# Diagonal blocks of k k' written transpose-ready by ScalarE, one VectorE transpose instead of four

## The edit

ScalarE's one copy of a Gram product to KK becomes six: four of 32 partitions, which put the diagonal 32 x 32 blocks into the tile KD, where all four quadrants of partitions have the same columns and the head index runs fastest, and two that put the off-diagonal blocks, which TensorE reads in `cross_a`, into KO. VectorE then transposes KD to Nb in one operation over 128 partitions. The inversion has 65 operations instead of 68, and the plan of its fillers (`given`) is shortened to match.

```diff
@@ -23,7 +23,7 @@
 KCR = 4
 KR = 64 + D
 RING = 4
-INV = 68
+INV = 65
 FIRST_INV = 2
 
 
@@ -73,7 +73,10 @@
         kg = [cb(f"kg{i}", [128, 2 * NP * C]) for i in range(GB)]
         kc = [cb(f"kc{i}", [128, KQ + 2 * PW]) for i in range(KCR)]
         vn = [cb(f"vn{i}", [128, PW]) for i in range(2)]
-        KK = [cb(f"KK{i}", [128, NU, C]) for i in range(2)]
+
+
+        KD = [cb(f"KD{i}", [128, HC, NU]) for i in range(2)]
+        KO = [cb(f"KO{i}", [128, NU, HC]) for i in range(2)]
         MT = [cb(f"MT{i}", [128, NP, C]) for i in range(2)]
         XH = cb("XH", [128, NU, C])
         TH = cb("TH", [128, NU, HC])
@@ -270,7 +273,7 @@
                 for p in range(NP):
                     for a in (0, 64):
                         u = NP * (t % SL) + p
-                        m = e.matmul(R[a:a + HC, HC * p:HC * p + HC], KK[t // SL % 2][a + HC:a + C, u, 0:HC],
+                        m = e.matmul(R[a:a + HC, HC * p:HC * p + HC], KO[t // SL % 2][a + HC:a + C, u, :],
                                      XH[a + HC:a + C, u, HC:C], start=True, stop=True)
                 m.then_inc(f_mm, 1)
 
@@ -442,9 +445,15 @@
         def _(e):
             def gram_out(n, src):
                 e.wait_ge(gram_mm, n + 1)
-                j = n % GB
-                e.activation(KK[n // GB % 2][:, 2 * NP * j:2 * NP * (j + 1), :],
-                             src[:, :].rearrange("p (u c) -> p u c", c=C), ACT.Copy).then_inc(gram_sb, 1)
+                u, par = slice(2 * NP * (n % GB), 2 * NP * (n % GB + 1)), n // GB % 2
+                blocks = src[:, :].rearrange("p (u c) -> p u c", c=C)
+                for quad in range(4):
+                    a, c = 32 * quad, HC * (quad % 2)
+                    e.activation(KD[par][a:a + 32, :, u].rearrange("p j u -> p u j"), blocks[a:a + 32, :, c:c + HC],
+                                 ACT.Copy)
+                for a in (HC, C + HC):
+                    m = e.activation(KO[par][a:a + HC, u, :], blocks[a:a + HC, :, 0:HC], ACT.Copy)
+                m.then_inc(gram_sb, 1)
 
             def norm(g):
                 e.wait_ge(ss_rdy, g + 1)
@@ -585,20 +594,19 @@
                 if n == 0:
                     e.wait_ge(gram_sb, GB * (g + 1))
                     e.wait_ge(tb_zero, g + 1)
-                if n >= 4:
+                else:
                     e.wait_ge(inv_own, inv_done[0])
-                if n < 4:
-                    a, c = 32 * n, HC * (n % 2)
-                    m = e.transpose(nb[a:a + 32], KK[g % 2][a:a + 32, :, c:c + HC].rearrange("p u j -> p j u"))
-                elif n == 4:
+                if n == 0:
+                    m = e.transpose(nb, KD[g % 2][:, :, :])
+                elif n == 1:
                     m = e.scalar_tensor_tensor(nb, nb, -1.0, g3, ALU.mult, ALU.mult)
                 elif n == INV - 1:
                     m = e.tensor_tensor(tb, tb, g3, ALU.mult)
                 else:
-                    j = (n - 5) // 2
+                    j = (n - 2) // 2
                     w, lo = j + 1, j + 1
                     pr = prod[:, 0:(HC - lo) * w].rearrange("p (i c) -> p i c", c=w)
-                    if n % 2:
+                    if n % 2 == 0:
                         m = e.tensor_tensor(
                             pr, Nb[:, HC * j + lo:HC * j + HC].unsqueeze(2).to_broadcast([128, HC - lo, w]),
                             Tb[:, HC * j:HC * j + w].unsqueeze(1).to_broadcast([128, HC - lo, w]), ALU.mult)
@@ -615,7 +623,7 @@
                 return lo, hi, prod[:, first:first + (hi - lo) * (j + 1)].rearrange("p (i c) -> p i c", c=j + 1)
 
             def invert_first():
-                for n in range(5):
+                for n in range(2):
                     inv_step(0, n)
                 for j in range(HC - 1):
                     w = j + 1
@@ -771,7 +779,7 @@
             invert_out(1)
             for g in range(1, NG):
                 ahead, F0 = g + 1 < NG, NF * (g - 1)
-                given = (0, 0, 0, 1, 2, 0, 0, 0, 1, 0, 0, 0, 1)
+                given = (0, 0, 0, 1, 0, 0, 0, 0, 1)
                 inv = filler(g + 1, shares(9 * (SL - FIRST_INV) - 5, given)) if ahead else nothing
                 for s in range(SL):
                     t, last = SL * g + s, s == SL - 1
```

## The program it belongs to

```python
k_n = k / (np.linalg.norm(k, axis=-1, keepdims=True) + 1e-06)
for t in range(S):
    y[:, :, t] = np.einsum('bhd,bhde->bhe', q[:, :, t], state)
    v_old = np.einsum('bhde,bhd->bhe', state, kt)
    state = state + bt[:, :, :, None] * np.einsum('bhd,bhe->bhde', kt, vt - v_old)
...
g = np.where(pos, h, np.where(neg, 0.0, (h + beta) ** 2 / (4.0 * beta)))   # first MLP, h = x @ w_in
x = g @ w_out
...
g = h * np.clip(h + 3.0, 0.0, 6.0) / 6.0                                   # second MLP
return g @ w_out
```

## Baseline

| | |
|---|---|
| time, median of 3 runs | 1197.79 us (1197.49 to 1198.59) |
| profiled execution: its time, its span | 1199.86 us, 1198.0 us |
| busy in the span: PE, DVE, ACT, POOL | 1089.0, 903.0, 444.2, 287.9 us |
| start to the first chain, 15 to 57 us: PE, DVE, ACT busy | 11.21, 41.64, 4.66 us |
| first chain, 57 to 110 us: PE, DVE, ACT busy | 40.05, 46.64, 19.25 us |
| a stretch beside the first MLP, 230 to 350 us: PE, DVE, ACT busy | 108.89, 109.33, 47.11 us |
| MLPs alone, 720 to 1198 us: PE, DVE, ACT busy | 469.35, 274.43, 169.53 us |

### Its profile

The page is one execution under the profiler, slowest core; times in us unless marked ns, Lnnn a source line. Parts: engine busy times, 40 slices in busy tenths (PEclk is TensorE's granted clock), DMA queues, the critical chain, the costliest instruction groups (busy, mean ns, idle before and its releaser), DMA issues. The chain is left out here.

```text
span 1198.0 us, 22173 instructions
## 1 busy us (share of the span) xinstructions
PE 1089.0 (91%) x9424; PEld 858.1 (72%) x9424; DVE 903.0 (75%) x1512; ACT 444.2 (37%) x962; POOL 287.9 (24%) x194
## 2 busy tenths in 40 slices
PE   5069989898998899898989999999999999999998
PEld 5057766576666676676667776788888888888886
DVE  7989799979998899879996677998644444445443
ACT  3032433443443433343334445454332323332322
POOL 2521322323323322243223334445200000000000
PEclk7555999999999989899999999999999999999999
DMA  6014212412242222222222213233000000000000
GB/s 251 0 54 160 80 61 96 164 51 77 92 150 74 85 84 85 105 88 84 90 77 85 97 54 94 91 95 103 27 27 1 27 1 27 1 27 1 27 1 26
DMA packets 29922, 84.46 MB, mean 70 GB/s; under 512 B 4096, under 2 KB 4224, under 8 KB 29824
## 3 DMA queue, kind: packets, MB, share of 16 engines
q1 hardware_dynamic: 29824, 83.05, 20.5%
HBM read 78.32 MB, written 4.72 MB: 69 GB/s over the span
## 5 line engine op out<-in xcount | busy, mean ns | idle before, releaser
L837 POOL TENSOR_TENSOR wlo<-wraw,whi 128x768 fp32r<-128x768 f32 x82 | 158.0, 1927 | 413.5 <-ACT whi L494 413.5
L1007 DVE SCALAR_TENSOR_TENSOR gf<-ua,ub 128x512 f32<-128x512 f32 x96 | 68.1, 709 | 179.7 <-ACT ub L964 179.7
L347 PE MATMUL ybank<-ghi,whi 128*128 128x512 f32 x240 | 110.4, 460 | 28.6 <-DVE ghi L711 28.3
L931 PE MATMUL ybank<-ghi,whi 128*128 128x512 f32 x336 | 131.1, 390 | 2.0 <-DVE ghi L1010 2.0
L932 PE MATMUL ybank<-ghi,wlo 128*128 128x512 f32 x336 | 130.8, 389 | 0.0
L1012 DVE TENSOR_TENSOR glo<-gf,ghi 128x512 fp32r<-128x512 f32 x112 | 109.8, 981 | 3.9
L333 PE MATMUL hbank<-xhi,whi 128*128 128x512 f32 x240 | 106.2, 442 | 0.9 <-DVE xlo L697 0.9
L498 ACT ACTIVATE ua<-hbank 128x512 f32<-128x512 f32 x80 | 47.2, 590 | 142.0 <-PE hbank L335 142.0
L348 PE MATMUL ybank<-ghi,wlo 128*128 128x512 f32 x240 | 97.8, 408 | 0.0
L334 PE MATMUL hbank<-xlo,whi 128*128 128x512 f32 x240 | 97.3, 405 | 0.0
L335 PE MATMUL hbank<-xhi,wlo 128*128 128x512 f32 x240 | 97.0, 404 | 0.0
(11 more groups left out here) (156 smaller groups left out, 2397.0 us busy)
## 6 DMA issues: line engine op xcount, KB each, us to landing
wraw<-w_mlp SPq DMA_DIRECT2D x112, 384.0 KB, 3.0
kc<-chain_in SPq DMA_DIRECT2D x48, 448.0 KB, 4.1
kblk<-k_block SPq DMA_DIRECT2D x6, 768.0 KB, 7.0
out_t<-x SPq DMA_DIRECT2D x6, 768.0 KB, 3.2
kg<-gram_in SPq DMA_DIRECT2D x16, 256.0 KB, 5.0
x<-gram_in SPq DMA_DIRECT2D x2, 768.0 KB, 6.0
x<-chain_in SPq DMA_DIRECT2D x1, 1024.0 KB, 13.8
x<-gram_in SPq DMA_DIRECT2D x1, 512.0 KB, 11.6
```

Source lines behind the costliest of these rows:

```text
L347: e.matmul(ybank[k][:, :], wh[:, c], ghi[F % 2][:, :], start=f == 0, stop=False)
L837: e.tensor_tensor(wlo[L % RING][:, :], wraw[L % 2][:, :], whi[L % RING][:, :].bitcast(fp32), ALU.subtract).then_inc(wlo_sb, 1)
L931: e.matmul(ybank[k][:, :], whi[f][:, c], ghi[f % 4][:, :], start=f == 0, stop=False)
```

## Expected

Beside the first MLP, VectorE and TensorE were both taken as about 90% busy, with VectorE setting the pace in the transpose step. The sum was 1197.8 - 22 - 4 - 1 + 10 = 1180.8 us, predicted as 1181, range 1169 to 1193 us.

## Measured

Change in run time: +2.1%.

The changed kernel took 1222.45 us (median of 4 runs, 1221.04 to 1225.27) against 1198.19 us before: 1.0211 times the time before, 95% interval 1.0198 to 1.0225. It is slower by 24 us, where 17 us less was forecast.

A forecast was written before the change was run, and what follows sets the result against it.

The forecast's parts named there:

- VectorE sets the pace in the step that holds the transposes: Rounds beside the first MLP: this step takes 19.49 us against 13.01 us for a last-round step without inversion.
- the four rounds beside the MLP: Rounds running the recurrence beside the first MLP: removing three transposes each was counted as 4 x 5.5 = 22 us saved.
- Under the first chain: Inversion under the first chain, where VectorE is busy 46.6 of 53 us: 4 us saved.
- At the start: Start of the kernel: a 5.9 us gain, mostly eaten by longer copies ahead of the transpose, counted as 1 us.
- The remaining transpose costs what a transpose of 128 partitions cost: VectorE, each round: the one transpose kept costs the same, so 3 x 1.97 = 5.9 us is saved.
- A copy of 256 columns is bounded by 0.386 us: ScalarE's Gram copies: six take 2.3 us together against 0.598 us for one, 1.7 us more per product, 6.9 per round.
- One and a half of a round's four copies land on the path, 10 us in all: First two steps of a round: 1.5 of four longer copies delay the kernel, 2.5 us per round, 10 us in all.
- The clock: TensorE's clock: the forecast's sum has no term for it.
- The strongest case for slower: All four longer copies land each round, 27.6 us against 22 us from transposes, nothing elsewhere: 1203 us; slower given chance 0.07.

## Review

### Why the prediction was wrong

The main cause: the six copies per Gram product cost 59.4 us, where the forecast counted 10 us (and some 5 us at the start, which it set against the gain there), while the single transpose brought 35.1 us, where it counted 27 (32 with those 5). With ScalarE's one copy put back and the single transpose kept, on blocks that are not rearranged, the kernel took 1163.09 us; with the six copies 1222.45 us; before the change 1198.19 us. The gain was real, and the price on the other engine was larger.

A round is eight steps of the recurrence, and in four of the rounds ScalarE copies the next round's Gram products in steps 0 and 1. The profiled executions with six copies and with one are 57.5 us apart (1219.3 and 1161.8 us). Steps 0 and 1 of the four rounds hold 49.7 us of this: 31.8 us stayed when spare matmuls kept TensorE's clock up while it waited for ScalarE, and 17.9 us, the price of the slow clock, went. Another 7.0 us lie ahead of the first chain of steps.

- **VectorE sets the pace in the step that holds the transposes: right.** That step fell by 4.1 us, from 19.49 to 15.36, and TensorE is now busy for all of it; the later steps of the same round gave 0.65 us more. The term was 22 us in the four rounds beside the MLP; with ScalarE's copy put back those rounds won 24 us by the trace (22.4 us outside steps 0 and 1, and 1.3 us in these). Under the first chain 4 us were counted and 6.8 measured with the one copy. At the start 1 us was counted and 1.1 measured with the six copies, but 8.1 with the one copy, since the six hold the first transpose back by 7.7 us.
- **The remaining transpose costs what a transpose of 128 partitions cost: too high.** It took 1.24 us against 1.93, because the new layout lets it read a row from end to end. With the layout turned round, so that the copies write runs of 32 elements and the transpose reads with a stride, it took 2.01 us. The stride had not gone: it had moved to ScalarE, which bears it 4 times per Gram product and 16 times per round.
- **A copy of 256 columns is bounded by 0.386 us: wrong, and this is the first failed step.** That row was of a copy that writes runs. Into the new tile, with 128 bytes from one element to the next, the same 256 columns took 0.608 us, while the two copies into runs took 0.376. So a Gram product cost 2.59 us more, not 1.7. Writing runs instead, with all six copies kept, brought the kernel from 1222.45 to 1200.28 us. That kernel has both lengths as the forecast priced them (copies 0.375 us for 0.386, transpose 2.01 us for 1.93) and still misses its 1180.8 us by 19 us, so the length of the copies explains 22 us of the miss of 42 us, and the next two steps the greater part of the rest. The Trainium skill, page "ScalarE: Activation LUTs", section "What ACT_TABLE_LOAD costs", gives 186 ns and 0.833 ns per column for an operation with immediate scale and bias, from which 0.40 us is an estimate for 256 columns: the copies into runs agree with it (0.376), the strided ones do not (0.608). The page "SBUF — State Buffer" of the Trainium skill, section "Door 1: The DMA port swizzle", says that accesses which change to another 16-byte line each time pay for it; the 0.608 us agrees with that in kind.
- **One and a half of a round's four copies land on the path, 10 us in all: wrong, the second failed step.** All four did. Before the change TensorE waited for no copy of a Gram product; after it, in one round, it waited 2.24 us for the PSUM bank Q before the masked products of step 0, 2.55 us for the copy Us, which stands behind the six copies on ScalarE, 2.15 us before the transposes of step 1, and 1.61 us before the masked products of step 2: 8.6 us of the 10.3 us by which the copies of four Gram products grew. Where the copies write runs, and so have the length of the forecast, steps 0 and 1 of the four rounds still lost 25.9 us, the slow clock included, where it counted 10. ScalarE was idle for more than half of those steps before, which says nothing of who waits behind a given copy. Moving the copies of one of the four Gram products behind Us took the time to 1214.0 us, and a wait of 2.2 us for the next copy, Yt, came in place of the wait for Us.
- **The clock stood in the sum at nothing, without a reason: the third failed step.** Behind the gaps TensorE's granted clock fell from 1.00 to 0.83 and 0.91 in steps 0 and 1, matmuls of 512 columns starting 0.43 us apart instead of 0.23. That this costs, and is not just a sign of the waits, was shown by filling the gaps with spare matmuls that fit them: the clock stayed at 1.00 and the kernel took 1203.19 us, 19.3 us less than without them. In the trace 3.7 to 6.3 us of this fell in steps 0 and 1 of each of the four rounds. The page "TensorE: Matmul & The Clock Gate" of the Trainium skill, section "Part 1: The HAM clock gate", says that the clock depends on how busy the array has lately been; the trace and this run agree.

The strongest case for slower in the forecast was 1203 us: all four copies landing, at 1.7 us each. It had the right waits and lacked the stride and the clock. The 22 us of the stride and the 19 us of the clock overlap, since shorter copies also make shorter gaps (the granted clock of step 0 rose from 0.83 to 0.90 with copies into runs), so they are not to be added. What both removed together would give was not tried.

### What to carry to other kernels

When a layout is changed so that one engine reads without a stride, price the engine that now writes with it, from a row of that form or by measuring it, not from a dense copy of the same size. When work moves to an engine with idle time, look at each place where it is put for who waits next behind it in that engine's order; where TensorE is the one who waits, add what its clock loses after the gap to the wait itself.

### What the runs showed of the hardware

- A ScalarE copy of 32 partitions x 256 elements of fp32 from PSUM took 0.375 us into runs of 32 elements and 0.608 us into elements 128 bytes apart, as much as a dense copy of 128 x 512 (0.598 us).
- A VectorE transpose of 128 x 1024 took 1.24 us from a row read from end to end and 2.01 us from one read with a stride; with 32 partitions and a stride, 1.97 us.
- Behind a gap of 2.24 us in TensorE's work, eight matmuls of 512 columns in a row started 0.43 us apart (1.2 GHz) instead of 0.23; spare matmuls in such gaps, 6 to 10 in each, brought 19 us in a kernel of 1222 us. With 12 to 16, which ran past the gaps, they brought 4.7 us.
